# Dense stage of an attention and two-MoE kernel: the next unit's scores issued behind this unit's output and state update

### Which function is being tuned?

```python
def _attn_ref(r, k, v, w, u):                 # B, H, S, D = 4, 8, 768, 48
    state = zeros((B, H, D, D))
    for t in range(S):
        kt, vt, rt = k[:, :, t], v[:, :, t], r[:, :, t]
        cur = einsum('bhd,bhe->bhde', u[None] * kt, vt)
        y[:, :, t] = einsum('bhd,bhde->bhe', rt, state + cur)
        state = w[None, :, :, None] * state + einsum('bhd,bhe->bhde', kt, vt)

def _moe_ref(x, w_in, w_out):                 # x 3072 x 384, w_in 384 x 2048
    h = np.maximum(x @ w_in, 0.0)
    return h * h @ w_out

def _moe2_ref(x, w_gate, w1, w2):             # 8 experts of 384 tokens each
    ...                                       # tokens assigned by descending logit
    for e in range(E):
        out[assigned == e] = np.maximum(x[assigned == e] @ w1[e], 0.0) @ w2[e]
```

### What does the change do?

Scores of unit b+1 are now issued in the same step as Y and ST of unit b (steps 3, 7, 11, 14 in the first block; 2, 6, 10, 14 in the others), behind ST. From the second to the fourth block the last joint step also holds the scores of the next block's first unit; scores stand by themselves only at step 0 of the first two blocks, 2 of 20 times. Scores keep banks P[0] and P[1], Y and X2 share P[2], and ST goes to the U bank that the next up projection will use, which therefore waits for VectorE's state addition. X2 moves to steps 4, 8, 12, 15. VectorE's scaling of r and k moves up (second and later blocks: from steps 3, 7, 11, 15 to 1, 5, 9, 13; first block: 7, 11, 15 to 6, 10, 14, with the second unit's left at step 2) and stands behind the low part of the hidden rows instead of ahead of it. In the first two steps of the first block the low parts stay where they were. VectorE takes the tasks of a step in the order ST, Y, AT, X2.

```diff
--- before.py
+++ after.py
@@ -347,36 +347,44 @@
 
 
 
-        TASK_STEP = {"AT0": 0, "AT1": 0, "Y": 2, "ST": 2, "X2": 3}
-
-        def tasks_of(att, moe, post):
-
-            if not att:
-                return [(3 + 2 * b, "X2", b) for b in range(BATCH)]
-            return [(4 * b + (step if post or b or kind in ("AT0", "AT1") else 3), kind, b) for b in range(BATCH)
-                    for kind, step in TASK_STEP.items() if (post if kind == "X2" else att)]
-
-        def tasks_at(s, *which):
-
-            return [(n, kind, b) for n, (step, kind, b) in enumerate(tasks_of(*which)) if step == s]
-
-        def scale_at(s, att, moe, post):
-
-            if not att:
+        def joint_steps(c):
+
+            return (3, 7, 11, 14) if c == 1 else (2, 6, 10, 14)
+
+        def tasks_at(c, s):
+
+            if c == NC:
+                return [("X2", (s - 3) // 2)] if s in (3, 5, 7, 9) else []
+            found = [("AT", 0)] if c <= 2 and s == 0 else []
+            if s in joint_steps(c):
+                b = joint_steps(c).index(s)
+                found += [("Y", b), ("ST", b)]
+                if b + 1 < BATCH or 1 < c < NC - 1:
+                    found.append(("AT", b + 1))
+            if c >= 2 and s in (4, 8, 12, 15):
+                found.append(("X2", min(s // 4, BATCH) - 1 if s < 15 else BATCH - 1))
+            return found
+
+        def scale_at(c, s):
+
+            if c == NC:
                 return None
-            return {3 if post else 2: 1, 7: 2, 11: 3}.get(s)
-
-        def diagonal_at(s, att, moe, post):
-
-            if not att:
+            at = {2: 1, 6: 2, 10: 3} if c == 1 else {1: 1, 5: 2, 9: 3}
+            if c + 1 < NC:
+                at[14 if c == 1 else 13] = BATCH
+            return at.get(s)
+
+        def diagonal_at(c, s):
+
+            if c == NC:
                 return None
-            return {1 if post else 0: 0, 4: 1, 8: 2, 12: 3}.get(s)
-
-        def joined_at(s, att, moe, post):
-
-            if not att:
+            return ({0: 0, 4: 1, 8: 2, 12: 3} if c == 1 else {0: 0, 3: 1, 7: 2, 11: 3}).get(s)
+
+        def joined_at(c, s):
+
+            if c == NC:
                 return None
-            return {1: 0, 5: 1, 9: 2, 13: 3}.get(s)
+            return ({1: 0, 5: 1, 9: 2, 13: 3} if c == 1 else {1: 0, 4: 1, 8: 2, 12: 3}).get(s)
 
         def v_head(b, h):
 
@@ -392,9 +400,11 @@
 
             return bank[n % 4 * 32:n % 4 * 32 + 32, n // 4 * 128:(n // 4 + 1) * 128]
 
-        def task_bank(n, att):
-
-            return P[n % 3] if att else P[n % 2]
+        def task_bank(c, s, kind, b):
+
+            if kind == "ST":
+                return U[(s + 1) % 2]
+            return P[b % 2] if c == NC else P[2]
 
         def hidden_tile(low, m, s):
 
@@ -778,8 +788,8 @@
                         if att or s < HRING:
                             after(act, down_mm, g - HRING + 1)
                         copy(hidden_tile(0, m, s), hr[:, s % 2, :]).then_inc(hh_done, 1)
-                    for n, kind, b in tasks_at(s, att, moe, post):
-                        task(c, q, task_bank(n, att), kind, b)
+                    for kind, b in tasks_at(c, s):
+                        task(c, q, task_bank(c, s, kind, b), kind, b)
                     if not att and s == 6:
                         act.wait_ge(fold_mm, 2)
                         copy(fold[:, :, 0, :], fold_turned.rearrange("p (n e) -> p n e", e=EP)).then_inc(fold_h_done, 1)
@@ -949,12 +959,12 @@
 
             def task(c, q, bank, kind, b):
                 u = BATCH * c + b
-                if kind in ("AT0", "AT1"):
-                    n = int(kind[2])
-                    dve.wait_ge(at_mm, 2 * u + n + 1)
-                    dve.wait_ge(y_mm, u)
-                    tt(AT[:, n:HEADS:2, :], bank[:, :].rearrange("p (h i) -> p h i", h=4),
-                       upper[:, :].unsqueeze(1).broadcast_to([128, 4, CHUNK]), ALU.mult).then_inc(at_done, 1)
+                if kind == "AT":
+                    for n in range(2):
+                        dve.wait_ge(at_mm, 2 * u + n + 1)
+                        dve.wait_ge(y_mm, u)
+                        tt(AT[:, n:HEADS:2, :], P[n][:, :].rearrange("p (h i) -> p h i", h=4),
+                           upper[:, :].unsqueeze(1).broadcast_to([128, 4, CHUNK]), ALU.mult).then_inc(at_done, 1)
                 if kind == "ST":
                     dve.wait_ge(sdec_done, u - BATCH + 1)
                     dve.wait_ge(st_mm, u + 1)
@@ -1013,26 +1023,23 @@
                     if moe:
                         dve.wait_ge(relu_done, g + 1)
                         tt(hr[:, s % 2, :], hr[:, s % 2, :], hr[:, s % 2, :], ALU.mult).then_inc(sq_done, 1)
-                    if diagonal_at(s, att, moe, post) is not None:
-                        diagonal(c, diagonal_at(s, att, moe, post))
+                    if diagonal_at(c, s) is not None:
+                        diagonal(c, diagonal_at(c, s))
                     if moe and not post and s == 0:
                         split_chunk(1)
                     opening = moe and not post and s < 2
                     if opening:
-                        if s == 1:
-                            for n, kind, b in tasks_at(0, att, moe, post):
-                                task(c, q, task_bank(n, att), kind, b)
+                        for kind, b in tasks_at(c, 0) if s == 1 else ():
+                            task(c, q, task_bank(c, 0, kind, b), kind, b)
                         hidden_low(m, s)
                     else:
-                        for n, kind, b in tasks_at(s, att, moe, post):
-                            task(c, q, task_bank(n, att), kind, b)
-                    if joined_at(s, att, moe, post) is not None:
-                        joined(c, joined_at(s, att, moe, post))
-                    scale(c, scale_at(s, att, moe, post))
-                    if s == 15 and c + 1 < NC:
-                        scale(c + 1, 0)
+                        for kind, b in sorted(tasks_at(c, s), key=lambda t: ("ST", "Y", "AT", "X2").index(t[0])):
+                            task(c, q, task_bank(c, s, kind, b), kind, b)
+                    if joined_at(c, s) is not None:
+                        joined(c, joined_at(c, s))
                     if moe and not opening:
                         hidden_low(m, s)
+                    scale(c, scale_at(c, s))
                     if not att and s == 4:
                         dve.wait_ge(fold_mm, 1)
                         nc.vector.tensor_copy(fold_t[:, 0:128], P[2][:, 0:128])
@@ -1375,24 +1382,6 @@
             pe.wait_ge(ones_set, 1)
             keep_warm(WARM_UP[0], ACC[2])
 
-            def evacuated(c, kind, b):
-
-                u = BATCH * c + b
-                if kind == "AT0":
-                    pe.wait_ge(at_done, 2 * u + 1)
-                if kind == "AT1":
-                    pe.wait_ge(at_done, 2 * u + 2)
-                if kind == "Y":
-                    pe.wait_ge(xlo_done, u + 1)
-                if kind == "ST":
-                    pe.wait_ge(st_done, u + 1)
-                if kind == "X2":
-                    pe.wait_ge(row_done, u - 2 * BATCH + 1)
-                    if b == 0:
-                        pe.wait_ge(lt_done, c - 1)
-                    if b == 1:
-                        pe.wait_ge(lg_done, c - 1)
-
             def scores(u, r_t, k_t, banks):
                 pe.wait_ge(scaled, u + 1)
                 for p in range(PAIRS):
@@ -1463,22 +1452,34 @@
                              start=(k == 0), stop=(k == KT - 1), skip_group_check=True)
                 return ins
 
-            def task(c, which, n, kind, b):
-                att, _, post = which
-                bank, banks = task_bank(n, att), 3 if att else 2
-                if n >= banks:
-                    evacuated(c, *tasks_of(*which)[n - banks][1:])
-                elif n == 0:
-                    after(pe, st_done, BATCH * c if att else NT)
-                    after(pe, xlo_done, BATCH * c if att else NT)
-                    if post:
-                        after(pe, row_done, BATCH * (c - 2))
-                        after(pe, lg_done, c - 2)
+            def task(c, s, kind, b):
                 u = BATCH * c + b
+                bank = task_bank(c, s, kind, b)
                 r_t, k_t = rk[:, b % 2, 0, :, :], rk[:, b % 2, 1, :, :]
-                if kind == "AT1":
-
-                    scores(u, r_t, k_t, (P[(n - 1) % 3], P[n % 3]))
+                if kind == "AT":
+
+                    pe.wait_ge(at_done, 2 * u)
+                    scores(u, r_t, k_t, P[0:2])
+                if kind == "Y":
+
+                    pe.wait_ge(xlo_done, max(u, BATCH))
+                    if c > 1:
+                        after(pe, row_done, BATCH * (c - 2) + b)
+                    if c > 1 and b == 1:
+                        pe.wait_ge(lt_done, c - 1)
+                    if c > 1 and b == 2:
+                        pe.wait_ge(lg_done, c - 1)
+                if kind == "ST":
+
```

(15 more changed lines are left out.)

### Where does the old version spend its time?

One profiled execution on the slowest core, in us unless ns is written; L12 is line 12 of the kernel. 1 busy time (PEld: TensorE's weight loads), 2 busy tenths in 40 slices (PEclk: granted clock), 3 DMA queues, 4 the chain that ended last, 5 costly groups with the idle time before them and its releaser, 6 DMA issues.

```text
span 799.9 us, 16845 instructions
## 1 busy us (share of the span) xinstructions
PE 784.1 (98%) x6663; PEld 653.0 (82%) x6663; DVE 539.7 (67%) x1280; ACT 273.3 (34%) x511; POOL 183.5 (23%) x169
## 2 busy tenths in 40 slices
PE   8899999999999999999999999989999999999996
PEld 5777777777777778777777888668999999999996
DVE  7998667767776777767776545575866757767321
ACT  3544333334433344334343444311222122122321
POOL 5544222222121222222220030000123221231311
PEclk9999999999999999999999999999999999999999
DMA  8744236666666656666685566327557456574950
GB/s 276 238 136 136 83 109 211 217 193 229 217 216 208 212 190 209 214 215 211 213 267 174 181 205 203 133 94 267 188 223 261 161 218 229 220 251 143 343 213 30
DMA packets 62910, 158.72 MB, mean 198 GB/s; under 512 B 8304, under 2 KB 11632, under 8 KB 62832
## 3 DMA queue, kind: packets, MB, share of 16 engines
q1 hardware_dynamic: 56880, 144.28, 53.2%
q0 software_dynamic: 3072, 9.44, 3.6%
q10 hardware_dynamic: 2880, 3.93, 1.3%
HBM read 106.24 MB, written 51.38 MB: 197 GB/s over the span
## 4 chain that ended last, share of the span: by engine, by line
PE 91%; DMA 4%; DVE 2%; issue 1%; SPq 1%; POOL 0%; ACT 0%; POOLq 0%; DVEq 0%
PE ACC L1544 25%; PE U L1518 24%; PE U L1724 13%; PE ACC L1737 12%; PE P L1635 3%; DMA stage<-in_dw 3%; PE P L1401 3%; PE P L1418 2%; PE P L1488 2%; PE P L1410 1%; PE ACC L1581 1%; PE P L1500 1%; DMA WL<-split_low 1%; PE P L1660 1%; PE P L1462 0%
## 5 line engine op out<-in xcount | busy, mean ns | idle before, releaser
L1015 DVE TENSOR_TENSOR hr<-hr 128x512 f32<-128x512 f32 x96 | 70.0, 729 | 78.1 <-ACT hr L774 78.1
L1518 PE MATMUL U<-XH,WH 128*128 128x512 f32 x285 | 112.9, 396 | 0.0
L1518 PE MATMUL U<-XH,WL 128*128 128x512 f32 x285 | 112.7, 395 | 0.0
L1518 PE MATMUL U<-XL,WH 128*128 128x512 f32 x285 | 112.5, 395 | 0.0
L774 ACT ACTIVATE hr<-U 128x512 f32<-128x512 f32 x96 | 57.2, 596 | 156.5 <-PE U L1518 154.3
L1544 PE MATMUL ACC<-HH,WH 128*128 128x512 f32 x252 | 105.4, 418 | 0.6 <-DVE HL L1000 0.6
L1544 PE MATMUL ACC<-HL,WH 128*128 128x512 f32 x252 | 99.7, 396 | 0.0
L1544 PE MATMUL ACC<-HH,WL 128*128 128x512 f32 x252 | 99.5, 395 | 0.0
L1050 DVE TENSOR_TENSOR stage<-stage 128x512 fp32r<-128x512 f32 x80 | 69.3, 867 | 23.8 <-ACT stage L754 21.5
L754 ACT ACTIVATE HH<-hr 128x512 fp32r<-128x512 f32 x84 | 53.2, 633 | 82.3 <-DVE hr L1015 82.3
L886 ACT ACTIVATE HH<-U 128x384 fp32r<-128x384 f32 x64 | 31.5, 492 | 145.4 <-PE U L1724 142.4
(11 more groups left out here) (252 smaller groups left out, 1488.6 us busy)
## 6 DMA issues: line engine op xcount, KB each, us to landing
stage<-in_ew SPq DMA_DIRECT2D x80, 256.0 KB, 3.5
split_high<-stage SPq DMA_DIRECT2D x80, 256.0 KB, 2.0
split_low<-stage SPq DMA_DIRECT2D x80, 256.0 KB, 2.5
WH<-split_high SPq DMA_DIRECT2D x40, 512.0 KB, 5.9
WL<-split_low SPq DMA_DIRECT2D x40, 512.0 KB, 6.5
tok<-in_tok SPq DMA_DIRECT2D x24, 640.0 KB, 6.8
rk<-in_rk SPq DMA_DIRECT2D x22, 448.0 KB, 5.8
stage<-in_dw SPq DMA_DIRECT2D x8, 768.0 KB, 7.6
```

What stands on the lines that cost most here:

```text
L1015: tt(hr[:, s % 2, :], hr[:, s % 2, :], hr[:, s % 2, :], ALU.mult).then_inc(sq_done, 1)
L1518: ins = mm(U[s % 2][:, :], w_up((WH, WL)[a], k, s), (XH, XL)[b][:, q, k, :], start=(n == 0), stop=(n == 3 * KT - 1))
```

### How long did it take before?

| what | value |
|---|---|
| time, median of 3 runs | 802.54 us (801.8 to 803.26) |
| time of the profiled execution | 801.81 us |
| its span | 799.9 us |
| TensorE busy | 784.1 us (98%), 6663 matmuls |
| VectorE busy | 539.7 us (67%) |
| ScalarE busy | 273.3 us (34%) |
| GpSimd busy | 183.5 us (23%) |
| TensorE busy in 100 to 420 us of the span | all of it |
| granted TensorE clock of the span | 0.999 |

### What did the forecast say?

TensorE was taken to bound the dense stage, without idle time between 100 and 420 us. From 802.5 us, 3.6 us gained and 3.2 us of stall gave 802.1, stated as 801.9 us; range 799.8 to 804.0 us.

### Did it help?

About level: a run takes 0.15% more time than it did.

The changed kernel takes 803.5 us (median of 22 runs, 801.57 to 805.23), the kernel before 802.16 us beside it (22 runs, 800.53 to 803.62). The ratio is 1.0015, 95% interval 1.0008 to 1.0022: slower by 0.15%, where 801.9 us and a small gain were forecast. The time lies inside the forecast's range of 799.8 to 804.0 us, but on the side that was not forecast. The profiled execution took 803.8 us, with a span of 801.9 us.

A forecast was written before the change was run, and what follows sets the result against it.

The forecast's parts named there:

- The gain: Dense stage: each of 18 merged score visits saves one slower exit of 0.20 us, 3.6 us in all.
- The forecast's faster way: Merged visits also save their entry, 0.1 us more each, and the first-block stall is half as long: 799 us; faster 0.30.
- The stall and its length: First block, second unit's scores: TensorE waits about 3.2 us once for VectorE's scaling of r and k.
- The failed step: First-block stall entered in the sum as about 3.2 us lost, part of which may be absorbed.
- the sum: 802.5 - 3.6 + 3.2 = 802.1 us, given as 801.9 because part of the stall may be absorbed.
- the forecast change: Whole kernel: from 802.5 us to 801.9 us, called practically no change; same 0.50.
- The forecast's two ways to another side: Faster: entries saved too and half the stall, 799 us (0.30). Slower: a second first-block stall, 804.5 us (0.20).
- Later steps have room: Later steps have several microseconds of room for the scaling and the state addition that the next up projection awaits.
- The forecast's slow side: A second stall of the same kind in the first block, VectorE reaching the state addition late: 804.5 us; slower 0.20.

### Why was the prediction wrong: the stall was priced as its idle time alone?

The main cause: in the first block of the changed kernel the second unit's scores are issued a step earlier, where VectorE is still behind from the opening. TensorE stands idle for 3.33 us, and then runs at half clock until about 53 us of the span, which costs another 3.1 us. These 6.4 us are more than the 3.6 us that 18 merges bring. With these scores back in their own step, the first unit's state update back in a bank that no up projection waits for, and the other 17 merges kept, the kernel took 798.31 us against 802.68 us before (0.9948, interval 0.9933 to 0.9963).

- **The gain was right.** The forecast was 0.20 us for each of 18 scores that no longer stand alone between an up and a down projection, 3.6 us. From the second block on the changed kernel gained 0.19 to 0.21 us per unit, 3.00 us over 15 units, and the step from state update to scores cost nothing extra (69.25 + 0.49 = 69.74, scores at 69.75 us). The Trainium skill, TensorEngine Tiling (Array Packing), Key Properties, says that changing the tiling mode drains TensorE. The trace agrees for the way back to full tiles: the nine down matmuls take 2.30 us behind scores or a state update (tiles of 48*128 and 128*48) and 2.10 us behind an up projection or behind X2, whose tiles are 128*128 as well. For the step from state update to scores, also a change of tile shape, it shows 0.01 us. What else may be in the 0.20 us was not tested. The forecast's faster way counted 0.1 us more for the entry of each visit; the 0.19 to 0.21 us per unit leave no room for it.
- **The stall and its length were right.** The forecast was a wait of 3.2 us at this place, because VectorE now forms the low part ahead of the scaling; it was 3.33 us, ended by the scaling at 46.28 us. With the scaling ahead of the low part again the wait was 1.92 us.
- **The failed step is the price of the stall.** It was entered in the sum as 3.2 us, the idle time alone, and even a little less, "as part of the stall may be absorbed"; what the matmuls behind the wait would cost was put at nothing. In the profile of the changed kernel the scores behind the wait took 2.08 us in place of 1.09, the nine down matmuls 4.14 in place of 2.29 and the nine up matmuls 2.35 in place of 2.10: (2.08 + 4.14 + 2.35) - (1.09 + 2.29 + 2.10) = 3.09 us. The granted clock was 0.50 from 48 to 52 us. The term should have been 6.4 us. With 15 matmuls in the idle time, whose results nobody uses, the scores started at the same moment, the clock stayed at 1.00 in the profile and the same groups took 1.09, 2.29 and 2.10 us: there the idle time had brought the clock down. The median gained only 1.2 us by it (801.93 against 803.15), and a third of its single runs had a mean granted clock of 0.996, where no run of the kernel before is under 0.997: it did not help in full every time. The Trainium skill, TensorE: Matmul & The Clock Gate, section HAM oscillation, describes such a chain: TensorE waits, the clock is throttled, and the next matmuls start cold. The trace agrees, with the granted clock at 0.50 behind the 3.33 us wait.
- **With the term mended the sum fits the dense stage.** -3.6 + 3.33 + 3.09 - 0.32 (idle time at the second unit's scores in the kernel before, now gone) = +2.5 us. From the first unit's output to the last one's the changed kernel needed 397.03 us against 394.30, +2.73 us, and 396.65 us in a second profile, +2.35 us. The 2.73 us hold 0.3 us of a wait at the first block's last unit that the second profile does not have. The medians differ by only 1.3 us (803.5 against 802.16). The profiled executions do so by 2.0 us (803.8 against 801.81). Why the medians show about 1 us less than the dense stage lost was not found. The slow stretch may be shorter in some executions (granted clock 0.994 to 0.997 in the 22 runs, 0.995 in the profiled one), but 12 more runs with a clock of 0.993 to 0.996 differ from before by still less, 0.8 us. So it is in part luck that the forecast change, -0.6 us, missed the measured +1.3 us by only 1.9 us, where its stall term alone was short by 3.2 us. The forecast's two ways to another side, 799 and 804.5 us, also lay outside its own range.
- **"Later steps have room" held, but the first unit was left out of it.** The prediction found several microseconds of room for the state addition that the next up projection waits for. In the later steps no up projection waited for it. At the first unit there was no room: with only the second unit's scores put back to their own step, that up projection waited 2.31 us for the state addition, and the kernel took 801.08 us. In the changed kernel the longer wait ahead of the scores hid it. The forecast's slow side, a second stall of the same kind, was thus present as a hidden one; it was not what made the kernel slower.

### What carries over to other kernels?

Moving small matmuls next to others of their kind saves a fixed amount per visit, here 0.20 us, and can be summed over visits from one row pair. Check every visit against the engine that feeds it, the first ones most of all, since a schedule that is periodic in the steady state starts on engines that are behind; leave the odd one where it was. Price an idle gap of TensorE by the gap and by what the granted clock does behind it, and after removing a wait look for the next one that it covered.

### What did the runs show of the hardware that was not expected?

The granted clock answered to gaps of similar size in different ways. After 3.33 us of idle TensorE the matmuls ran at half clock for about 6.6 us, from 46.4 to 53 us (3.09 us lost, and 3.02 us in the second profile). After 1.92 us they ran at full speed for the scores and then slowly for one group of nine (3.84 us against 2.30, 1.54 us lost). After 2.31 us, in the kernel with only the second unit's scores put back, which had a down projection between the state update and the wait, nothing slowed in the profiled execution: the granted clock stayed at 1.00. In other runs of that kernel it did not: six of 12 had a mean clock of 0.995 or 0.996, where the kernel before was never under 0.997, and took 801.36 to 803.3 us against 799.64 to 800.79 us of the other six. In these profiles the length of the gap alone does not order the three, and one or two profiles each are too little for a rule, as the clock does not do the same in every run.
